# Two couples at a time: grouped scores and transpositions in the expert stage of an attention and mixture-of-experts kernel

### What is the reference?

```python
def _moe_ref(x, w_gate, wq, wk, wv, wo):      # B, S, D = 2, 768, 512; E, Hd, K = 4, 64, 2
    logits = x @ w_gate
    topk = np.argpartition(-logits, K, axis=-1)[..., :K]
    ...                                        # w: softmax over the two chosen logits
    for e in range(E):
        q, k, v = x @ wq[e], x @ wk[e], x @ wv[e]
        scores = scale * (q @ k.transpose(0, 2, 1))
        scores = np.where(causal, -1000000000.0, scores)
        scores = scores - scores.max(-1, keepdims=True)
        a = np.exp(scores)
        a /= a.sum(-1, keepdims=True) + 1e-09
        ye = a @ v @ wo[e]
        ...                                    # out += (gate weight of e) * ye
```

### Which lines change?

On TensorE, from couple 4 on, the scores of two couples are followed by the transpositions of two couples and the value products of two couples. The transposition groups (4 and 3 blocks) take banks 4, 5 and 6 in turn, and all quads take bank 7, so the products of a quad wait for the normalization of the one before. `neg_max` gets two slots, so that the maxima of a couple no longer wait for the exponentials of the couple before. ScalarE's evacuations are put in another order. At the end of a batch the two pieces of other work (`local_scores` or `residual`) stand together behind the last transpositions. On VectorE the preparations for the next batch move: two key maxima to k = 0, the others to 3 and 5, the value sums to 7, 9, 11 and 12, the first keys to 11.

```diff
@@ -131,7 +131,7 @@
         gate = sb("gate", [P, NI, E], F32)
         gsum = sb("gsum", [P, NI], F32)
         gate_n = sb("gate_n", [P, NI, E], F32)
-        neg_max = sb("neg_max", [P, 2], F32)
+        neg_max = sb("neg_max", [P, 2, 2], F32)
         eden = sb("eden", [P, 2, 2], F32)
         erden = sb("erden", [P, 2, 2], F32)
         weight = sb("weight", [P, 2, 2], F32)
@@ -215,9 +215,11 @@
             o = P * first_block(u)
             return bank(2 * (u // 2 % 2), o + a, o + z)
 
-        def quad_bank(q):
-
-            return 6 + q % 2
+        QUAD_BANK = 7
+
+        def group_bank(k, g):
+
+            return 4 + (2 * k + g) % 3
 
         def q_bank(pair):
 
@@ -512,14 +514,15 @@
                 for u in (2 * k, 2 * k + 1):
                     o, w = P * first_block(u), P * key_blocks(tile_expert(u)[0])
                     nc.scalar.activation(probs[:, k % 2, o:o + w], scores_of(u, 0, w), ACT.Exp,
-                                         bias=neg_max[:, u % 2:u % 2 + 1]).then_inc(p_ready, 1)
-
-            def couple_evacuate(b, k):
+                                         bias=neg_max[:, k % 2, u % 2:u % 2 + 1]).then_inc(p_ready, 1)
+
+            def couple_evacuate(b, k, groups=(0, 1)):
                 if k >= T_RING:
                     act.wait_ge(pv_done, b * UNITS + 2 * (k - T_RING + 1))
-                for g, (a, z) in enumerate(GROUPS):
+                for g in groups:
+                    a, z = GROUPS[g]
                     act.wait_ge(t_done, (b * COUPLES + k) * 2 + g + 1)
-                    nc.scalar.activation(probsT[:, k % T_RING, P * a:P * z], bank(4 + g, 0, P * (z - a)), copy
+                    nc.scalar.activation(probsT[:, k % T_RING, P * a:P * z], bank(group_bank(k, g), 0, P * (z - a)), copy
                                          ).then_inc(t_freed, 1)
 
             def mixing_high(b):
@@ -578,10 +581,15 @@
                 q_high(b, 2)
                 q_high(b, 3)
                 for k in range(COUPLES + 2):
-                    if k >= 2:
+                    if 2 <= k < 4 or k >= COUPLES:
                         couple_evacuate(b, k - 2)
+                    elif k % 2 == 0 and k >= 4:
+                        couple_evacuate(b, k - 2, (0,))
                     if k < COUPLES:
                         couple_exp(b, k)
+                    if 4 <= k < COUPLES and k % 2 == 1:
+                        couple_evacuate(b, k - 3, (1,))
+                        couple_evacuate(b, k - 2)
                     if k < 2:
                         for e in (2, 3):
                             k_high(b, e, TA * k, TA if k == 0 else S)
@@ -741,15 +749,15 @@
 
             def couple_max(b, k):
                 dve.wait_ge(s_done, b * UNITS + 2 * (k + 1))
-                if k >= 1:
-                    dve.wait_ge(p_ready, b * UNITS + 2 * k)
+                if k >= 2:
+                    dve.wait_ge(p_ready, b * UNITS + 2 * (k - 1))
                 for u in (2 * k, 2 * k + 1):
                     w = P * key_blocks(tile_expert(u)[0])
-                    nc.vector.tensor_reduce(neg_max[:, u % 2:u % 2 + 1], scores_of(u, 0, w), AX.X, ALU.max,
+                    nc.vector.tensor_reduce(neg_max[:, k % 2, u % 2:u % 2 + 1], scores_of(u, 0, w), AX.X, ALU.max,
                                             negate=True).then_inc(neg_max_made, 1)
 
             def expert_norm(b, q):
-                o = bank(quad_bank(q), 0, 4 * DV).rearrange("p (i c k) -> p i c k", i=2, c=2)
+                o = bank(QUAD_BANK, 0, 4 * DV).rearrange("p (i c k) -> p i c k", i=2, c=2)
                 dve.wait_ge(pv_done, b * UNITS + 4 * (q + 1))
                 nc.vector.tensor_scalar_add(eden[:], o[:, :, :, D], EPS).then_inc(eden_made, 1)
                 dve.wait_ge(eden_made, b * QUADS + (q + 1))
@@ -833,13 +841,16 @@
                         for e in (2, 3):
                             k_low(b, e, TA * (k - 1), TA if k == 1 else S)
                     if b + 1 < B:
-                        if k in (3, 4, 6, 8):
-                            key_maxima(b + 1, k // 2 - 1)
-                        if k == 10:
+                        if k == 0:
+                            key_maxima(b + 1, 0)
+                            key_maxima(b + 1, 1)
+                        if k in (3, 5):
+                            key_maxima(b + 1, k // 2 + 1)
+                        if k in (7, 9, 11, 12):
+                            value_sums(b + 1, min(k // 2 - 3, 2) if k < 12 else 3)
+                        if k == 11:
                             first_keys(b + 1, 0)
                             first_keys(b + 1, 1)
-                        if k in (6, 8, 10, 12):
-                            value_sums(b + 1, k // 2 - 3)
                     if k % 2 == 1 and k >= 5:
                         expert_norm(b, k // 2 - 2)
                 if b + 1 < B:
@@ -987,13 +998,14 @@
 
             def couple_transpose(b, k):
                 pe.wait_ge(p_ready, b * UNITS + 2 * (k + 1))
-                if k == 0:
-                    pe.wait_ge(k_lo_made, b * K_PARTS + 2)
+                if k < 2:
+                    pe.wait_ge(k_lo_made, b * K_PARTS + (2 if k == 0 else 4))
                 for g, (a, z) in enumerate(GROUPS):
-                    if k >= 1:
-                        pe.wait_ge(t_freed, (b * COUPLES + k - 1) * 2 + g + 1)
+                    n = 2 * k + g
+                    if n >= 3:
+                        pe.wait_ge(t_freed, b * COUPLES * 2 + n - 2)
                     for j in range(a, z):
-                        last = nc.tensor.transpose(bank(4 + g, P * (j - a), P * (j - a) + P),
+                        last = nc.tensor.transpose(bank(group_bank(k, g), P * (j - a), P * (j - a) + P),
                                                    probs[:, k % 2, P * j:P * j + P], ident[:])
                     last.then_inc(t_done, 1)
 
@@ -1002,8 +1014,8 @@
                 pe.wait_ge(t_freed, (b * COUPLES + k + 1) * 2)
                 if k == 0:
                     pe.wait_ge(k_lo_made, b * K_PARTS + K_PARTS)
-                if k % 2 == 0 and k >= 4:
-                    pe.wait_ge(y_ready, b * QUADS + (k // 2 - 1))
+                if k % 2 == 0 and k >= 2:
+                    pe.wait_ge(y_ready, b * QUADS + k // 2)
                 for u in (2 * k, 2 * k + 1):
                     i, e = tile_expert(u)
                     n = key_blocks(i)
@@ -1012,7 +1024,7 @@
                         for half in range(2):
                             rows = slice(QT * half, QT * half + QT)
                             at = P * (first_block(u) + j) + QT * half
-                            last = mm(bank(quad_bank(k // 2), o, o + DV)[rows, :], probsT[:, k % T_RING, at:at + QT],
+                            last = mm(bank(QUAD_BANK, o, o + DV)[rows, :], probsT[:, k % T_RING, at:at + QT],
                                       v_exp[:, j, e, :], start=(j == 0), stop=(j == n - 1))
                     last.then_inc(pv_done, 1)
 
@@ -1131,26 +1143,28 @@
                 pe.wait_ge(logits_made, b * NI + NI)
                 couple_scores(b, 0)
                 queries_keys(b, 3, 0, TA)
-                for k in range(1, COUPLES + 3):
+                for k in range(1, 4):
+                    couple_scores(b, k)
+                    if k == 1:
+                        queries_keys(b, 3, TA, S)
+                    else:
+                        couple_transpose(b, k - 2)
+                for k in range(4, COUPLES + 4, 2):
                     if k < COUPLES:
                         couple_scores(b, k)
-                    if k == 1:
-                        queries_keys(b, 3, TA, S)
-                    if k == COUPLES:
+                        couple_scores(b, k + 1)
+                    if k < COUPLES + 2:
+                        couple_transpose(b, k - 2)
+                        couple_transpose(b, k - 1)
+                    else:
                         pe.wait_ge(p_ready, (b + 1) * UNITS - 2)
-                        if b + 1 < B:
-                            local_scores(b + 1, 0)
-                        else:
-                            residual(0, 0)
-                    if 0 <= k - 2 < COUPLES:
-                        couple_transpose(b, k - 2)
-                    if k == COUPLES + 2 and b + 1 < B:
-                        local_scores(b + 1, 1)
-                    elif k == COUPLES + 2:
-                        residual(0, 1)
-                    if k % 2 == 0 and k >= 4:
-                        couple_values(b, k - 4)
-                        couple_values(b, k - 3)
+                        for r in range(2):
+                            if b + 1 < B:
+                                local_scores(b + 1, r)
+                            else:
+                                residual(0, r)
+                    couple_values(b, k - 4)
+                    couple_values(b, k - 3)
 
                 if b == 0:
                     pe.wait_ge(mixing_made, 1)
```

### What did one profiled run look like?

One profiled execution on the slowest core, in us unless ns is written; L12 is line 12 of the kernel. 1 busy time (PEld: TensorE's weight loads), 2 busy tenths in 40 slices (PEclk: granted clock), 3 DMA queues, 4 the chain that ended last, 5 costly groups with the idle time before them and its releaser, 6 DMA issues.

```text
span 452.3 us, 8017 instructions
## 1 busy us (share of the span) xinstructions
PE 432.5 (96%) x3292; PEld 369.0 (82%) x3292; DVE 186.4 (41%) x418; ACT 165.1 (36%) x358; POOL 67.7 (15%) x69
## 2 busy tenths in 40 slices
PE   0899999999899999999999999999999999999997
PEld 0788988889788988989788888888888888888885
DVE  6668556884677376552441542210111111111110
ACT  1487137775775138762221322221111113111112
POOL 4287300000000505200533330000000000000000
PEclk9999999999999999999999999999999999999999
DMA  8886026802246135000322410002000002000002
GB/s 243 245 203 154 28 70 188 233 2 62 64 117 197 43 95 184 2 3 1 104 102 74 141 46 2 0 1 93 0 1 0 0 1 93 1 0 0 1 0 93
DMA packets 25348, 32.68 MB, mean 72 GB/s; under 512 B 14720, under 2 KB 14736, under 8 KB 25312
## 3 DMA queue, kind: packets, MB, share of 16 engines
q1 hardware_dynamic: 24656, 29.57, 22.4%
q0 software_dynamic: 656, 2.60, 1.9%
HBM read 25.87 MB, written 3.15 MB: 64 GB/s over the span
## 4 chain that ended last, share of the span: by engine, by line
PE 88%; ACT 4%; DVE 3%; DMA 2%; SPq 1%; issue 0%; ACTq 0%; DVEq 0%
PE ps L943 21%; PE ps L944 21%; PE ps L942 21%; PE ps L1015 5%; PE ps L897 4%; PE ps L996 3%; PE ps L924 3%; PE ps L981 2%; PE ps L910 2%; DMA vT<-in_v_cols 2%; PE ps L936 2%; PE ps L983 2%; ACT probs L514 1%; PE ps L1023 1%; SPq L310 1%; DVE neg_max L748 1%
## 5 line engine op out<-in xcount | busy, mean ns | idle before, releaser
L796 DVE SCALAR_TENSOR_TENSOR h_lo<-ps,h_hi 128x512 fp32r<-128x512 f32 x48 | 33.2, 692 | 141.1 <-ACT h_hi L553 140.4
L553 ACT ACTIVATE h_hi<-ps 128x512 fp32r<-128x512 f32 x48 | 28.8, 600 | 144.4 <-PE ps L944 144.2
L944 PE MATMUL ps<-h_hi,w2b_lo 128*128 128x512 f32 x156 | 61.4, 393 | 0.0
L943 PE MATMUL ps<-h_lo,w2b_hi 128*128 128x512 f32 x156 | 61.3, 393 | 0.0
L942 PE MATMUL ps<-h_hi,w2b_hi 128*128 128x512 f32 x156 | 60.7, 389 | 0.0
L897 PE MATMUL ps<-k_win,q_bd 128*128 128x120 f32 x192 | 28.1, 294 | 13.0 <-DVE k_win L644 11.5
L943 PE MATMUL ps<-y_lo,wf_hi 128*128 128x512 f32 x96 | 38.1, 397 | 0.0
L942 PE MATMUL ps<-y_hi,wf_hi 128*128 128x512 f32 x96 | 38.0, 396 | 0.0
L944 PE MATMUL ps<-y_hi,wf_lo 128*128 128x512 f32 x96 | 38.0, 396 | 0.0
L897 PEld LDWEIGHTS ps<-k_win,q_bd 128*128 128x128 f32 x192 | 25.8, 208 | 13.9 <-issue 13.6
L943 PEld LDWEIGHTS ps<-h_lo,w2b_hi 128*128 128x128 f32 x156 | 29.3, 188 | 7.2
(11 more groups left out here) (135 smaller groups left out, 858.0 us busy)
## 6 DMA issues: line engine op xcount, KB each, us to landing
v_win<-in_v_rows SPq DMA_DIRECT2D x24, 195.0 KB, 3.0
stage<-in_w_up SPq DMA_DIRECT2D x8, 512.0 KB, 4.0
w_stage<-in_w_down SPq DMA_DIRECT2D x16, 256.0 KB, 4.4
kT<-in_k_cols SPq DMA_DIRECT2D x8, 400.0 KB, 6.2
q_bd<-in_q_tiles SPq DMA_DIRECT2D x48, 64.0 KB, 4.1
vT<-in_v_cols SPq DMA_DIRECT2D x8, 384.0 KB, 6.2
q_b<-q_a SPq DMA_DIRECT2D x16, 192.0 KB, 3.2
out_t<-out_sb SPq DMA_DIRECT2D x11, 256.0 KB, 2.0
```

What stands on the lines that cost most here:

```text
L553: nc.scalar.activation(h_hi[:, n % 2, :], bank(4 + n % 2), ACT.Relu).then_inc(h_hi_made, 1)
L796: nc.vector.scalar_tensor_tensor(h_lo[:, n % 2, :], bank(4 + n % 2), 0.0, h_hi[:, n % 2, :], ALU.max, ALU.subtract).then_inc(h_ready, 1)
L943: mm(out, w_hi, x_lo, start=False, stop=False, skip_group_check=True)
L944: return mm(out, w_lo, x_hi, start=False, stop=stop, skip_group_check=True)
```

### What were the times without the change?

| | |
|---|---|
| median of 3 runs | 452.5 us (452.44 to 453.35) |
| profiled execution, own time | 454.12 us |
| its span | 452.3 us |
| TensorE busy | 432.5 us (96%) |
| VectorE busy | 186.4 us (41%) |
| ScalarE busy | 165.1 us (36%) |
| granted TensorE clock | 1.0 |

### Did it help?

The kernel now needs 2.5% more time.

The changed kernel takes 464.43 us (median; 463.52 to 465.43) against 452.93 us before: 1.0252 times as long, 95% interval 1.0226 to 1.0279, or 11.5 us more. The profiled execution took 463.52 us, its span is 461.7 us.

A forecast was written before the change was run, and what follows sets the result against it. TensorE was taken to bound the steady expert stage; row maximum, exponential and evacuation its head. Terms 0.4 + 6.2 + 0.8 + 0.6 + 1.6 = +9.6 us, lowered to +8.7 us, gave 461.2 us, range 457.5 to 463.5.

The forecast's parts named there:

- the term for the head of batch 0: Expert stage head, batch 0: late key load delays couple 1's row maximum, +6.2 us; scores 5 before transpositions 2, about +0.8 us.
- the lowering: Whole sum: part of the last terms should hide, so +8.7 us was taken instead of +9.6 us.
- the steady part and the tail: Expert stage after its head: grouping about +0.4 us in all, plus delayed evacuations at the end, +0.8 us per batch.
- the head of batch 1: Expert stage head, batch 1: with no next batch to prepare, a loss of about +0.6 us.
- Grouping scores and transpositions saves nothing on TensorE: Steady expert stage: costly switches stay as frequent, so 0 to +0.1 us per two couples, about +0.4 us in all.
- The tail of the stage loses 0.8 us per batch: End of either batch: transpositions of couple 10 wait for evacuations queued behind two exponentials, +0.8 us per batch.

### Why the direction was right and the size too small

The main cause is a wait: VectorE, which works in order, was given the first two block maxima of the next batch's keys right behind the row maximum of couple 0, while those keys were still being loaded. It stood 6.0 us on the load, the row maximum of couple 1 stood behind it (its scores were there from about 71.3 us on, it began at 78.16 us), and TensorE stood 5.9 us for the exponentials of couple 1. With the key maxima back at their old places alone, the rest of the change kept, the kernel took 457.3 us; with the key maxima alone moved in the kernel before, 462.1 us; with the changed order on VectorE kept but the key loads issued some 19 us earlier, 457.7 us. So 7 to 8 of the 11.5 us hang on the moved maxima, and it is the load, not the place on VectorE, that costs: the head of batch 0's expert stage (scores of couple 0 to scores of couple 6) took 24.39 us, 17.71 us with the loads early and 17.00 us with the maxima back, so the place alone is worth 0.7 us. The rest, 3.6 us, stayed when the maxima were put back, so it goes with the grouping and what was changed along with it.

The forecast was 461.2 us, between 457.5 and 463.5 us; measured were 464.4 us. The mechanism was right, and the sizes were not. The forecast added its terms up to +9.6 us and lowered this to +8.7 us; stretch by stretch the traces show +11.5 us. Of the 2.8 us between, 1.2 us lie in the term for the head of batch 0 (7.0 us, measured 8.24 us), which is the step that failed most, 0.9 us in the lowering, 0.5 us in the steady part and the tail and 0.2 us in the head of batch 1. Step by step:

- *Grouping scores and transpositions saves nothing on TensorE, 0 to 0.1 us more per two couples.* Right in direction, too small. The period of two couples went from between 5.60 and 5.65 us to between 5.80 and 5.91 us. Part of it is a wait that the forecast left out: with three banks in turn the fourth group of two couples waits for ScalarE to empty the bank of the first, 0.2 us each time, 1.6 us in eight waits. With a first group of three instead of four blocks, and the key maxima back, this wait was halved to 0.1 us and the kernel 1.0 us faster by the medians (456.3 against 457.3 us, whose intervals overlap; the traces show 0.95 us). The Trainium skill, Perfetto Trace Analysis, section Optimizing Scalar/DVE Operations, says that where these engines are not saturated but cause bubbles on others, breaking up instructions may let the work be done sooner. The run bears on this from the side, for no instruction was broken up: the smaller of two evacuations was put first, it took 0.49 instead of 0.60 us, and the wait for it fell from 0.2 to 0.1 us.
- *The tail of the stage loses 0.8 us per batch to evacuations queued behind exponentials.* The steady part and the tail together were put at about 1.0 us per batch; measured 1.25 and 1.21 us, each within 0.25 us of the forecast.
- *The key maxima delay batch 0's head by 6.2 us and the scores of couple 5, now ahead of the transpositions of couple 2, add 0.8 us, 7.0 us.* The mechanism was right, the size was 8.24 us. Up to the end of the exponentials of couple 1 the head lost 6.5 us (14.32 us from the first scores on, 7.81 us before). The second load landed 7.2 us after the scores of couple 1 began, not 6.7 us: one trace had given 5.7 us from its issue to its landing, the traces with the moved maxima show 6.0, 6.4, 6.7 and 7.5 us. From there to the scores of couple 6 another 1.7 us were lost (10.07 against 8.34 us). With the loads early and the clock at 1.00 this stretch took 9.44 us, so the new order costs 1.1 us instead of 0.8. The other 0.6 us belong to a term that the forecast put at nothing, the clock: having stood for 5.9 us, TensorE ran at a granted clock of 0.50 for 3.5 us, and the scores of couple 3 with the transpositions of couple 1 took 3.49 us instead of the 1.84 us (1.15 + 0.69) that they take when it has not stood. The chain lost less than that 1.65 us, since it runs over ScalarE there. The 0.6 us are an estimate from two traces: with 44 matmuls put into the gap the clock fell as well, a little later, and the kernel took 464.1 us, no measurable gain. With the maxima alone moved in the kernel before, the same half clock lay on TensorE's own chain and cost 1.25 us. The Trainium skill, TensorE: Matmul & The Clock Gate, section Part 1: The HAM clock gate, says that the granted clock is either the half or the full one and falls when the engine is idle; the trace agrees, 1.00 from 72.0 to 74.5 us, just before the gap, and 0.50 behind it.
- *Batch 1's head loses 0.6 us.* Measured 0.83 us.
- *"Part of the last terms should hide", so 8.7 instead of the sum of 9.6 us.* This step failed as well. No row stood behind it, and nothing hid: the terms came out above their sizes. The sum alone, 462.1 us on the 452.5 us given for the kernel before, would have lain in the range's upper half and still 2.3 us short; the range had been set around a point that was already lowered, with no room for a later landing or a half clock.

### What carries over to other kernels?

Before work that waits for a load is moved forward in an in-order engine, read in the trace when that load is issued and when it lands, and not only whether the engine is idle there: 1.3 us of idle time were filled with work that stood 6 us. If the place is wanted, move the load first (here that took 24.39 us back to 17.71 us). Terms of a sum that rest on rows should not be cut for a hope that they hide, and a wait of several microseconds on TensorE wants a term for the clock behind it (here about 0.6 us where another engine's chain hid most of it, 1.25 us where nothing did).

### What did the runs show of the hardware?

The granted clock does not answer to a short idle time in the same way each time. In the local stage of batch 1 all kernels have the same gap of 1.51 us. In the changed kernel with the key maxima at their old places the clock fell behind it, and the stretch from token mixing to the scores of batch 1 took 57.90 us:

```profile
119.23:120.73 1.50, 0.65 (x6) 1.00 0.51 154
120.73:122.23 1.50, 1.50 (x10) 0.55 0.30 66
122.23:124.23 2.00, 2.00 (x21) 0.50 0.00 0
```

In the changed kernel it stayed up at the same place, and the stretch took 56.35 us:

```profile
126.29:127.79 1.50, 0.65 (x6) 1.00 0.69 163
127.79:129.29 1.50, 1.50 (x24) 1.00 0.26 57
```

That is 1.55 us between executions, without any change to that stretch; three of eight traces had it (the others are the one with the key maxima alone moved and the one with 66 matmuls put into the gap). For differences of this size the stretches of the trace say more than two spans.
